# GpSimd issues the row gather of a slot behind both low parts of h

## The edit

In each step GpSimd makes the low parts of both halves of h first, and issues the gather of the slot behind them. The wait for the copied row numbers (`picked`), which stood ahead of the low part of half 0, now stands ahead of that of half 1. Both helpers are as before.

```diff
@@ -622,11 +622,10 @@
                 elif s == NT + 2:
                     first_mean()
                 if low:
-                    h_low_part(s, 0, picked=gather)
+                    h_low_part(s, 0)
+                    h_low_part(s, 1, picked=gather)
                 if gather:
                     gather_slot(1 - ring)
-                if low:
-                    h_low_part(s, 1)
                 if pick:
 
                     pool.wait_ge(xs_loaded[ring], (s - ring) * 8 + 32)
```

## The computation

```python
def _moe_ref(x, w_gate, w_output_gate, w1, w2):   # x: 2304 x 512, w1: 8 x 512 x 1024, w2: 8 x 1024 x 512
    logits = x @ w_gate
    e_idx = np.argmax(logits, axis=1)
    ...
    for e in range(E):
        mask = e_idx == e
        h = np.maximum(x[mask] @ w1[e], 0.0)
        ye = h @ w2[e]
        out[mask] = gate_w[mask, None] * eom[mask, e, None] * ye
```

## Baseline

| | before |
|---|---|
| time, median of 3 runs | 940.4 us (939.29 to 940.76) |
| time of the profiled execution | 940.01 us |
| its span | 938.4 us |
| TensorE matmul busy (PE) | 915.7 us, 98% |
| VectorE busy (DVE) | 454.1 us, 48% |
| ScalarE busy (ACT) | 326.2 us, 35% |
| GpSimd busy (POOL) | 284.6 us, 30% |
| mean granted TensorE clock | 0.991 |

### Its profile

The page is one execution under the profiler, slowest core; times in us unless marked ns, Lnnn a source line. Parts: engine busy times, 40 slices in busy tenths (PEclk is TensorE's granted clock), DMA queues, the critical chain, the costliest instruction groups (busy, mean ns, idle before and its releaser), DMA issues.

```text
span 938.4 us, 16792 instructions
## 1 busy us (share of the span) xinstructions
PE 915.7 (98%) x5593; PEld 802.8 (86%) x5594; DVE 454.1 (48%) x756; ACT 326.2 (35%) x765; POOL 284.6 (30%) x310
## 2 busy tenths in 40 slices
PE   9999995999999999999999999999999999999998
PEld 6888872888888888888889999999999999999997
DVE  5888868855517366464074332323333333333223
ACT  5666671444444443444332212212122112121111
POOL 2333353368667577774210000100010011001000
PEclk9999996999999999999999999999999999999999
DMA  7777773666436266455040000100010001000000
GB/s 167 184 182 178 212 271 104 211 192 212 134 134 224 90 211 196 141 157 166 14 146 1 23 23 1 41 16 11 23 34 11 22 22 45 0 0 21 13 1 34
DMA packets 94070, 90.77 MB, mean 97 GB/s; under 512 B 65712, under 2 KB 66160, under 8 KB 94032
## 3 DMA queue, kind: packets, MB, share of 16 engines
q1 hardware_dynamic: 82480, 63.75, 22.8%
q0 software_dynamic: 7808, 19.96, 6.5%
q10 hardware_dynamic: 3744, 6.58, 1.9%
HBM read 74.24 MB, written 16.02 MB: 96 GB/s over the span
## 4 chain that ended last, share of the span: by engine, by line
PE 95%; DVE 2%; ACT 1%; POOL 1%; issue 1%; ACTq 0%; DVEq 0%
PE ps L1621 32%; PE ps L1639 16%; PE ps L1539 15%; PE ps L1520 14%; PE ps L1381 4%; PE ps L1359 3%; PE ps L1369 2%; PE ps L1551 2%; PE ps L1335 2%; PE ps L1493 1%; PE ps L1349 1%; PE ps L1437 1%; PE ps L1425 1%; PE ps L1323 1%; PE ps L1598 1%
## 5 line engine op out<-in xcount | busy, mean ns | idle before, releaser
L1621 PE MATMUL ps<-n_t,arena 128*128 (+1 forms) x1728 | 312.8, 335 | 0.0
L1621 PEld LDWEIGHTS ps<-n_t,arena 128*128 128x128 f32 x1728 | 303.4, 188 | 6.1
L1639 PE MATMUL ps<-arena,u_split 128*128 128x512 f32 x648 | 162.8, 395 | 0.9 <-DVE u_split L1258 0.9
L1539 PE MATMUL ps<-arena,h_t 128*128 x600 | 145.5, 396 | 1.6 <-DVE h_t L1289 1.1
L1520 PE MATMUL ps<-arena,x_t 128*128 x600 | 144.4, 397 | 1.0 <-ACT x_t L825 1.0
L1639 PEld LDWEIGHTS ps<-arena,u_split 128*128 128x128 f32 x648 | 119.6, 188 | 23.5 <-ACT u_split L928 1.3
L1539 PEld LDWEIGHTS ps<-arena,h_t 128*128 128x128 f32 x600 | 110.4, 188 | 27.2 <-issue 5.1
L1520 PEld LDWEIGHTS ps<-arena,x_t 128*128 128x128 f32 x600 | 112.1, 190 | 23.9 <-issue 1.6
L1251 DVE TENSOR_TENSOR act_u<-act_u,ps 128x384 f32<-128x384 f32 x72 | 39.7, 552 | 178.2 <-ACT act_u L917 178.2
L1048 DVE CAST arena<-stage 128x2048 fp32r<-128x2048 f32 x39 | 67.2, 1724 | 112.1 <-PE ps L1539 109.4
L612 POOL TENSOR_TENSOR h_t<-h_raw_t,h_t 128x512 fp32r<-128x512 f32 x48 | 89.2, 1860 | 85.8 <-ACT h_raw_t L849 85.3
(11 more groups left out here) (191 smaller groups left out, 926.7 us busy)
## 6 DMA issues: line engine op xcount, KB each, us to landing
stage<-in_moe_w_dram SPq DMA_DIRECT2D x30, 1024.0 KB, 5.2
y_slots<-y_out ACTq DMA_DIRECT2D x25, 256.5 KB, 2.9
x_g<-x_rows SPq DMA_DIRECT2D x18, 256.0 KB, 6.3
v_local<-in_v_dram SPq DMA_DIRECT2D x24, 128.0 KB, 2.9
stage<-in_moe_w_gate_dram SPq DMA_DIRECT2D x3, 1024.0 KB, 5.0
stage<-in_moe_w_val_dram SPq DMA_DIRECT2D x3, 1024.0 KB, 5.0
stage<-in_moe_w_out_dram SPq DMA_DIRECT2D x3, 1024.0 KB, 5.0
qk_in<-in_q_dram SPq DMA_DIRECT2D x24, 96.0 KB
```

Of the source, the lines that this page charges most:

```text
L1539: last = mm_(ps[:, 6, :], h_t[:, pa, cc, :], arena[:, bass.ds(off + col, 512)], start=cc == 0 and n == 0, stop=cc == KF - 1 and n == 2)
L1621: last = mm_(ps[:, 2 * n + j % 2, 0:MT], arena[:, col:col + P], rows, start=cc == 0 and i == 0, stop=cc == KD - 1 and i == 2)
L1639: last = mm_(ps[:, 4 + t, :], u_split[:, j % 2, pa, t * P:(t + 1) * P], arena[:, at + pb * CH:at + pb * CH + 512], start=j == 0 and i == 0 ...
```

## On the chip

New time over old: 0.9969, so close to no change.

| | before | after |
|---|---|---|
| median, 11 runs each | 940.4 us (938.04 to 942.64) | 937.5 us (935.15 to 937.94) |
| profiled execution, its span | 940.01, 938.4 us | 937.52, 935.9 us |
| TensorE busy (PE) | 915.7 us | 913.9 us |
| VectorE busy (DVE) | 454.1 us | 462.0 us |
| GpSimd busy (POOL) | 284.6 us | 288.6 us |

The ratio is 0.9969 with a 95% interval of 0.9958 to 0.9980: faster by 0.31%, about 2.9 us. The prediction had 939.9 us and no more than 0.06%.

The account below looks back on a forecast made before the run. The prediction took TensorE to bound the kernel where the change acts. One wait of 0.54 us removed, with the later gather costing nothing, took 940.4 to 939.9 us (0.06%), range 938.9 to 941.0 us.

Parts of the forecast that it names:

- TensorE bounds the stage, and the change lets the second half end earlier.: Stage of expert slots, step about 12.4 us: TensorE bounds; the second half ends earlier by the length of the gather's issue.
- TensorE waited only once, for 0.5 us; in a late step there is about 1 us to spare, and an earlier half buys nothing.: TensorE's 24 products: one wait for GpSimd's low part; a late step needed the half at 427.8 us, ready at 426.85 us.
- The size of the one stall that was counted.: Early step, after the first twelve products: TensorE stood 0.54 us; the half about 1.8 us earlier removes that wait.
- The later gather costs nothing; at least about 3.9 us stay as slack.: Gather issued 1.3 to about 3 us later; rows landed at most 5.5 us after issue, turned 12.37 us after: no cost.
- The way to the other side: Low parts beside VectorE's splits slow each other, costing TensorE 0.1 us or more in 22 steps: about 942.6 us.
- The range of 938.9 to 941.0 us: Whole kernel, around 939.9 us: faster by over 0.2% 0.06, within 0.2% 0.89, slower by over 0.2% 0.05.

## Looking back

### Why the prediction was wrong: the mechanism was right, the wait was counted once where it came eight times

The main cause: in the kernel before, GpSimd finished the low part of the second half of h too late for the 13th of TensorE's 24 products by w2 in eight of 25 slots (a slot is a batch of 128 token rows), because it issued the row gather first. That cost 2.75 us of TensorE's time; the change moves the issue behind both halves, gives 0.3 us back in two slots where now the first half is late, and the kernel went from 940.4 to 937.5 us (ratio 0.9969, interval 0.9958 to 0.9980). With the gather left between the halves, and TensorE only taking the four products that need the low part last, the kernel took 937.13 us: the gain is the readiness of the half and not the place of the gather. Both remedies together took 937.19 us, within 0.4 us of either alone: they remove the same wait.

- **TensorE bounds the stage, and the change lets the second half end earlier.** Right. In the changed kernel no second half is late, and the 24 products of every slot run without a break.
- **TensorE waited only once, for 0.5 us; in a late step there is about 1 us to spare, and an earlier half buys nothing.** This step failed: it was eight waits and 2.75 us, and not one of 0.54 us. It read the number of waits from a view that lists idle time of the engine, and the spare time from one late step (slot 20), in which the second half came 0.9 us early. A product is recorded as about 390 ns long, but starts about 230 ns behind the one before it. In slot 6 product 13 started 387 ns behind product 12 instead of 226, and the record of product 12 is 388 ns long: it covers the hole, and no idle time is seen. The stalls were visible as lengths: 24 products in 6.03 us in the timeline and 5.78 us in the chain of work that ended last, where an undisturbed slot has 5.74 and 5.50 us. Seven of the eight stalls were of this kind: six of 0.28 to 0.31 us, and one of 0.20 us.
- **The size of the one stall that was counted.** 0.54 us of idle time was taken; the 24 products of that slot took 6.55 us before and 5.72 us after, so it cost 0.83 us. The hidden part is the same as above.
- **The later gather costs nothing; at least about 3.9 us stay as slack.** Right in its outcome, with a little less left than that: the issue moved beside VectorE's splits and took up to 3.26 us instead of 1.80 us, and rows landed up to 7.9 us behind the issue instead of 5.5 us. The least time between landing and turning fell from 7.63 to 3.48 us.
- **The way to the other side: low parts back to back, slowed beside VectorE's splits, leave TensorE short by 0.1 us or more in each of 22 steps.** It came true in two steps. In slots 4 and 10 the first low part took 3.3 us instead of 2.9 us, and the first product by w2 waited for it, by 0.17 and 0.15 us. VectorE's busy time rose from 454.1 to 462.0 us, but VectorE is no bound here.
- **The range of 938.9 to 941.0 us** hung on the sum of 0.54 us. With the eight slots it would have been 940.4 - 2.75 = 937.65 us, near the measured 937.52 us. That it is as near as 0.1 us is luck: it leaves out the 0.3 us lost in slots 4 and 10, and the two profiled executions differ by 2.49 us where the medians differ by 2.9 us.

That the margin is thin on every side was shown by two more runs. A needless GpSimd operation of about 1 to 2 us between the halves, with the gather behind, took the kernel to 951.9 us: 8.8 us more in the 24 products, and 5.4 us ahead of them, since GpSimd's low part of x came late and pushed back TensorE's own look-ups of the next slot's expert. The gather ahead of both halves took 941.11 us, like the kernel before: it made the first half late in six slots by 4.0 us in all.

### What to carry to other kernels

Before a wait on a busy, pipelined engine is priced by its recorded idle time, compare the lengths of equal batches of work (here 24 products: 5.74 or 6.03 us): a stall shorter than the overlap of two records shows only there. Check the margin in every repetition of a step, and above all in those in which a neighbour engine is busy, and not in one. In an in-order queue, work that nobody waits for soon goes behind work with a near deadline; or the consumer asks for the late operand last, which gave the same here.

### What the runs showed of the hardware

- Here a late operand cost TensorE more than its lateness. In six of the eight slots product 13 started 0.16 us later than in an undisturbed slot (3.01 instead of 2.85 us behind product 1), and products 13 to 24 took 0.13 us more (2.62 instead of 2.49 us from start to start), with product 14 328 ns behind product 13 instead of 227.
- Product 13 started 0.14 us behind the end of GpSimd's subtraction in all eight slots.
- GpSimd's subtraction of 128x512 took 1.28 us alone and up to 3.35 us beside VectorE's splits, and the issue of the gather 0.96 us alone and up to 3.26 us. In one step of the kernel before an issue began at 249.63 us, inside a VectorE cast that ended at 250.56 us, and ended 0.87 us behind it; the issue needs 0.96 us alone. It looks like waiting for the end of VectorE's operation and not like running slower beside it. The Trainium skill, "SBUF — State Buffer", section "SBUF: two separate sides", says that VectorE, in operations that use two ports, and GpSimd share a pair of ports that the first comer holds for its whole instruction, and that a DMA whose descriptors GpSimd writes is held up by it. The 0.87 us agree with such a wait; which ports the cast uses, no run here shows. In the changed kernel the issue that began at 251.14 us met two operations of VectorE in a row, which ended at 253.14 and 254.27 us, and itself ended at 254.40 us, 0.13 us behind the second; all eight issues of 3.25 or 3.26 us ended 0.12 or 0.13 us behind it.
- The Trainium skill, "Perfetto Trace Analysis", section "Identifying the Most-Contended Engine", calls TensorE's matmul busy share no good measure of how near the engine is to its best, because matmuls are pipelined. This trace agrees: the busy time of the whole page fell by 1.8 us (915.7 to 913.9 us), though the work is the same: stall time had been recorded as busy.
- TensorE's four look-ups of a slot's expert and place took about 0.30 us each for the read when undisturbed and up to 1.05 us in the kernel before, where the turning behind that one began 0.32 us late.
